# Order of the weight pieces, of one subtraction and of nine transposes at the ends of the quarters in a fused attention and two-expert-layer kernel

## What was changed

Four things are changed. The pieces of the weights are loaded and split in another order, and GpSimd's wait for the first quarter's normalised input stands before the split of the first output piece. GpSimd makes the lower half of the hidden tile for every tile, the last of a quarter included, which VectorE made. The scaling of the next quarter's input (X) moves from one place (30) to the next (31), where its split (XS) is. The attention of quarters 2 and 3 runs inside the layer's quarters 1 and 2; the nine transposes of its first pair of heads, which stood just ahead of that, between O of tile 10 and O of tile 11 of the layer's quarters 0 and 1, move into it, to the usual places 0 and 1.

```diff
--- before.py
+++ after.py
@@ -186,7 +186,6 @@
         s_xn, s_xh, s_xl = sem("s_xn"), sem("s_xh"), sem("s_xl")
         s_g, s_vv = sem("s_g"), sem("s_vv")
         s_silu, s_h, s_hh, s_hl = sem("s_silu"), sem("s_h"), sem("s_hh"), sem("s_hl")
-        s_hld = sem("s_hld")
         s_o, s_of = sem("s_o"), sem("s_of")
         s_x2 = sem("s_x2")
         s_x2h, s_x2l = sem("s_x2h"), sem("s_x2l")
@@ -231,14 +230,6 @@
         def wait_three(eng, done, i, f, each=1):
             wait_pair(eng, done, i, f, each, NSETS)
 
-        def wait_lower(eng, n):
-
-            i, f = divmod(n, FT)
-            if f == FT - 1:
-                eng.wait_ge(s_hld, i + 1)
-            else:
-                eng.wait_ge(s_hl, (FT - 1) * i + f + 1)
-
         def st_mid(i, f):
             return st_mids[f % NSETS if i == 0 else 0]
 
@@ -277,7 +268,8 @@
 
         CONST_T, CONST_BIAS, CONST_S, CONST_ALL = 6, 9, 15, 25
         PW = FF // NQ
-        PIECES = [(m, g) for g in range(NQ) for m in ("gate", "val", "out")]
+        PIECES = [("gate", 0), ("val", 0), ("gate", 1), ("out", 0), ("val", 1), ("out", 1),
+                  *((m, g) for g in range(2, NQ) for m in ("gate", "val", "out"))]
         EARLY = 4
         HI = {"gate": wgh, "val": wvh, "out": woh}
         LO = {"gate": wgl, "val": wvl, "out": wol}
@@ -319,8 +311,7 @@
         AT[STEP * NP].append(("N", 0))
         AT.setdefault(STEP * NP + 2, []).append(("SS", 0))
         AT.setdefault(STEP * NP + 4, []).append(("R", 0))
-        AT.setdefault(STEP * NP + 6, []).append(("X", 0))
-        AT.setdefault(3 * (FT - 2) + 1, []).append(("XS", 0))
+        AT.setdefault(3 * (FT - 2) + 1, []).extend([("X", 0), ("XS", 0)])
 
 
         FIRST = [(name, int(f)) for name, f in
@@ -355,8 +346,6 @@
                                 yield step, i + 1, pair
                         if 3 * f + sub == STEP * NP + 1 and i + 2 < NQ:
                             yield "C", i + 2, 0
-                        if 3 * f + sub == 3 * (FT - 2) + 2 and i + 2 < NQ:
-                            yield "AHEAD", i + 2, 0
 
         block = ctx.enter_context(nc.Block())
 
@@ -516,7 +505,6 @@
             piece_arrived(pool, n)
             if n < NPIECE and PIECES[n] == ("out", 0):
                 pool.wait_ge(s_exc, 2 * APARTS)
-            if n == EARLY - 1:
                 pool.wait_ge(s_xl, KT)
 
             pool.tensor_scalar(hi, stage_view(n % 2, *shape), 0.0, 1.0, ALU.add, ALU.mult).then_inc(s_whi, 1)
@@ -587,8 +575,7 @@
 
             for name, i, f in events():
                 if name == "V":
-                    if f < FT - 1:
-                        hidden_lo(FT * i + f)
+                    hidden_lo(FT * i + f)
                     if i == 0 and f < NPIECE - EARLY:
                         split(pool, EARLY + f)
                     if i == NQ - 1 and f < NE:
@@ -708,7 +695,7 @@
                         act.activation(act_sb[:, n % 2, :], act_sb[:, n % 2, :], ACT.Silu).then_inc(s_silu, 1)
                         continue
                     act.wait_ge(s_g, n + 1)
-                    wait_lower(act, n - 2)
+                    act.wait_ge(s_hl, n - 1)
                     act.activation(act_sb[:, n % 2, :], hid_ps[0][:, :], ACT.Silu).then_inc(s_silu, 1)
                 elif name == "V":
                     n = FT * i + f
@@ -924,7 +911,7 @@
                     if f == 0:
                         dve.wait_ge(s_rinv, 1)
                     if f >= 2:
-                        wait_lower(dve, f - 2)
+                        dve.wait_ge(s_hl, f - 1)
                     dve.tensor_tensor(act_sb[:, f % 2, :], hid_ps[0][:, :], r_first, ALU.mult).then_inc(s_gr, 1)
                 elif name == "O" and f == FT - 1 and i == 0:
                     for m in range(KT):
@@ -940,10 +927,6 @@
                     dve.wait_ge(s_vv, n + 1)
                     dve.tensor_tensor(act_sb[:, n % 2, :], hid_ps[1][:, :], act_sb[:, n % 2, :], ALU.mult
                                       ).then_inc(s_h, 1)
-                    if f == FT - 1:
-                        dve.wait_ge(s_hh, n + 1)
-                        dve.tensor_tensor(hid_lo[:, n % 2, :], act_sb[:, n % 2, :], hid_hi[:, n % 2, :].bitcast(F32),
-                                          ALU.subtract).then_inc(s_hld, 1)
                     if i == NQ - 1 and f == 2:
                         normalise_probs()
                     if i == NQ - 1 and f == FT - 1:
@@ -1001,14 +984,11 @@
             pe.wait_ge(s_const, CONST_T)
             for name, i, f in events():
                 u = NP * i + f
-                if name in ("T", "TQ") and i >= 2 and f == 0:
-                    continue
-                if name in ("T", "TK", "TQ", "AHEAD", "S", "KV", "Y"):
+                if name in ("T", "TK", "TQ", "S", "KV", "Y"):
                     n = PAIR_ORDER[f]
                     _, k_dm, q_dm, k_sm, sc_sb, banks, y_bank = own_of(i, f)
-                if name in ("T", "TK", "TQ", "AHEAD"):
-                    todo = {"AHEAD": ((0, a_tm, 1, s_ta), (1, k_tm, 2, s_tk), (2, q_tm, 0, s_tq)),
-                            "T": ((0, a_tm, 1, s_ta), (1, k_tm, 2, s_tk))[:2 if i else 1],
+                if name in ("T", "TK", "TQ"):
+                    todo = {"T": ((0, a_tm, 1, s_ta), (1, k_tm, 2, s_tk))[:2 if i else 1],
                             "TK": ((1, k_tm, 2, s_tk),), "TQ": ((2, q_tm, 0, s_tq),)}[name]
                     for which, tm, bank, done in todo:
                         if which and i == 0 and f < 2:
@@ -1120,7 +1100,7 @@
                                                   for j in range(KT)]).then_inc(s_vv, 1)
                 elif name == "O":
                     n = FT * i + f
-                    wait_lower(pe, n)
+                    pe.wait_ge(s_hl, n + 1)
                     if i == 0:
                         pe.wait_ge(s_wlo, piece_of(f, "out"))
                     for m in range(KT):
```

## The computation

```python
def _attn_ref(q, k, v, alpha):                 # (2, 8, 768, 48) each
    for t in range(S):
        state = alpha[:, :, t, :, None] * state + np.einsum('bhd,bhe->bhde', k[:, :, t], v[:, :, t])
        y[:, :, t] = np.einsum('bhd,bhde->bhe', q[:, :, t], state)
    return y

def _moe_ref(x, w_gate, w_val, w_out, rms_g):  # x (1536, 384), d_ff 1536
    rms = np.sqrt(np.mean(x * x, axis=-1, keepdims=True) + 1e-06)
    xn = x / rms * rms_g
    g = xn @ w_gate
    silu = g * (1.0 / (1.0 + np.exp(-g)))
    val = xn @ w_val
    return (silu * val @ w_out)

def _moe2_ref(x, domain_probs, w1, w2):        # 4 experts, 384 -> 1024 -> 384
    p = domain_probs / (domain_probs.sum(-1, keepdims=True) + 1e-09)
    for e in range(E):
        h = np.maximum(x @ w1[e], 0.0)
        out += p[:, e:e + 1] * (h @ w2[e])
    return out
```

## Where the time went without the edit

| | |
|---|---|
| median of 3 runs | 741.49 us (740.93 to 742.57) |
| profiled execution: its time, its span | 741.49 us, 739.4 us |
| granted TensorE clock, mean | 0.991 of full speed |
| TensorE busy | 721.6 us (98%), 4410 matmuls |
| VectorE busy | 271.5 us (37%) |
| ScalarE busy | 178.0 us (24%) |
| GpSimd busy | 202.4 us (27%) |
| DMA | 34.84 MB, 71630 packets |
| chain that ended last | TensorE 92%, SyncE's queue 3%, DMA 2%, GpSimd 1% |

### Its profile

One profiled execution on the slowest core, in us unless ns is written; L12 is line 12 of the kernel. 1 busy time (PEld: TensorE's weight loads), 2 busy tenths in 40 slices (PEclk: granted clock), 3 DMA queues, 4 the chain that ended last, 5 costly groups with the idle time before them and its releaser, 6 DMA issues.

```text
span 739.4 us, 11794 instructions
## 1 busy us (share of the span) xinstructions
PE 721.6 (98%) x4410; PEld 703.7 (95%) x4410; DVE 271.5 (37%) x509; ACT 178.0 (24%) x350; POOL 202.4 (27%) x195
## 2 busy tenths in 40 slices
PE   5889999999999999999999999999999999999998
PEld 4689999999999999999999999999999999999997
DVE  6665656655465544121221222122222222221222
ACT  3832234222522252231111111111111111111111
POOL 3467751121111117829810046000081000000000
PEclk9899999999999999999999999999999999999999
DMA  8893361004101002200410014000030000000000
GB/s 187 209 190 89 83 139 23 9 1 98 32 6 46 1 2 65 86 22 1 128 43 0 0 43 129 0 0 0 0 121 7 0 0 0 0 32 0 32 32 32
DMA packets 71630, 34.84 MB, mean 47 GB/s; under 512 B 53808, under 2 KB 70576, under 8 KB 71600
## 3 DMA queue, kind: packets, MB, share of 16 engines
q1 hardware_dynamic: 71600, 34.44, 18.7%
HBM read 31.48 MB, written 2.36 MB: 46 GB/s over the span
## 4 chain that ended last, share of the span: by engine, by line
PE 92%; SPq 3%; DMA 2%; POOL 1%; ACT 0%; issue 0%; DVE 0%; DVEq 0%
PE hid_ps L985 16%; PE hid_ps L987 16%; PE hid_ps L986 16%; PE out_ps L992 13%; PE out_ps L993 12%; PE out_ps L994 12%; SPq L378 2%; PE at_ps L1030 2%; PE at_ps L1044 1%; PE at_ps L1076 1%; PE at_ps L1069 1%; PE at_ps L1054 1%; DMA stage<-in_moe_w_out_dram 1%; DMA alpha_all<-in_alpha_dram 1%; SPq L387 1%; DMA stage<-in_moe_w_gate_dram 1%
## 5 line engine op out<-in xcount | busy, mean ns | idle before, releaser
L964 DVE SCALAR_TENSOR_TENSOR hid_lo<-hid_ps,hid_hi 128x384 fp32r<-128x384 f32 x128 | 71.3, 557 | 283.7 <-ACT hid_hi L737 283.7
L737 ACT ACTIVATE hid_hi<-hid_ps 128x384 fp32r<-128x384 f32 x128 | 62.8, 490 | 338.0 <-PE hid_ps L987 338.0
L585 POOL TENSOR_TENSOR hid_lo<-act_sb,hid_hi 128x384 fp32r<-128x384 f32 x44 | 44.8, 1017 | 173.8 <-ACT hid_hi L718 173.8
L992 PE MATMUL out_ps<-w2h_odd,hid_hi 128*128 128x384 f32 x192 | 64.9, 338 | 0.0
L992 PE MATMUL out_ps<-w2h_even,hid_hi 128*128 128x384 f32 x192 | 64.9, 338 | 0.0
L993 PE MATMUL out_ps<-w2l_odd,hid_hi 128*128 128x384 f32 x192 | 64.9, 338 | 0.0
L993 PE MATMUL out_ps<-w2l_even,hid_hi 128*128 128x384 f32 x192 | 64.9, 338 | 0.0
L994 PE MATMUL out_ps<-w2h_odd,hid_lo 128*128 128x384 f32 x192 | 64.8, 338 | 0.0
L994 PE MATMUL out_ps<-w2h_even,hid_lo 128*128 128x384 f32 x192 | 64.8, 337 | 0.0
L985 PE MATMUL hid_ps<-x2h,w1h_even 128*128 x192 | 64.4, 335 | 0.3 <-DVE x2l L953 0.3
L987 PE MATMUL hid_ps<-x2h,w1l_odd 128*128 x192 | 64.4, 335 | 0.0
(11 more groups left out here) (197 smaller groups left out, 1485.5 us busy)
## 6 DMA issues: line engine op xcount, KB each, us to landing
stage<-in_moe_w_dram SPq DMA_DIRECT2D x32, 384.0 KB, 3.1
alpha_all<-in_alpha_dram SPq DMA_DIRECT2D x8, 288.0 KB, 5.5
stage<-in_moe_w_out_dram SPq DMA_DIRECT2D x4, 576.0 KB, 4.0
stage<-in_moe_w_gate_dram SPq DMA_DIRECT2D x8, 216.0 KB, 4.1
stage<-in_moe_w_val_dram SPq DMA_DIRECT2D x8, 216.0 KB, 4.4
a_tm<-in_alpha_dram SPq DMA_DIRECT2D x9, 192.0 KB, 3.5
k_tm<-in_k_dram SPq DMA_DIRECT2D x9, 192.0 KB, 3.8
q_tm<-in_q_dram SPq DMA_DIRECT2D x9, 192.0 KB, 3.8
```

The source lines that it names most:

```text
L585: pool.tensor_tensor(hid_lo[:, n % 2, :], act_sb[:, n % 2, :], hid_hi[:, n % 2, :].bitcast(F32), ALU.subtract).then_inc(s_hl, 1)
L737: act.activation(hid_hi[:, f % 2, :], hid_ps[f % 2][:, :], ACT.Relu).then_inc(s_eh, 1)
L964: dve.scalar_tensor_tensor(out=hid_lo[:, f % 2, :], in0=hid_ps[f % 2][:, :], scalar=0.0, in1=hid_hi[:, f % 2, :].bitcast(F32), op0=ALU.max ...
L992: pe.matmul(dst, ah, bh, start=first, stop=False)
```

## Measured

The kernel now needs 0.56% more time.

The changed kernel took 745.15 us (median of 8 runs, 743.55 to 746.92) beside 741.21 us for the kernel before (8 runs, 739.05 to 742.57). The ratio is 1.0056, with a 95% interval of 1.0039 to 1.0074: by the ratio 4.2 us slower, between 2.9 and 5.5 us (the two medians lie 3.9 us apart).

What follows compares the result with a forecast made beforehand. TensorE, busy 98% of the span, was taken to set the end almost everywhere, so only its added waits count: 741.5 + 2.6 (quarter ends) + 0.4 (scaling the input), rounded down to 744.4 us, range 742.8 to 745.8 us.

Steps and rivals of the forecast that it cites:

- the two ends without transposes: Quarter boundaries where TensorE already waits 0.3 us for VectorE's subtraction: GpSimd's slower one adds 0.42 us each.
- a hole that stays as a wait: Two boundaries losing their nine transposes: about 0.9 us wait each; transposes cost 0.98 us again later, about 0.9 us each.
- The forecast of 2.6 us for all four ends: Quarter ends together: 0.42 us each at two boundaries, about 0.9 us each at the two that lose transposes.
- an input that is ready a little late: Next quarter's scaled input, just ready for its first product: 0 to 0.3 us lost at each of three boundaries.
- the swap of two weight pieces: At the start, same-size piece, one issue in place of four: difference taken as nothing, 1 us either way.
- the strongest way to the other side: First output piece lands so early that the start's 2.2 us wait vanishes: 741.9 us, not measurably slower.

## Looking back

### Why the forecast was right in direction and short in size

Stages are timed here between starts of one row that every hidden tile has once, VectorE's multiplication of gate and value (`DVE act_sb<-hid_ps,act_sb`). Quarters and tiles are counted from 0, so tile 11 is the last of a quarter.

**The main cause.** The change made the step before the last output product of each quarter slower and took away the work that filled it. With only these two parts changed (GpSimd instead of VectorE for the last lower half, and nine transposes no longer done ahead of that product) the kernel took 745.32 us, a ratio of 1.0052 to the kernel before; the whole change measured 1.0056. The last output product of a quarter directly follows the one before it, and its input passes through VectorE, ScalarE and the subtraction in a row. Before, TensorE waited 0.3 us twice there; changed, it waited four times, 4.0 us in all. Counted from the third hidden tile to the last, where profiles can be compared closely, these two parts cost 3.8 of the 4.65 us; the other 0.9 us came from moving the scaling of the next input (the changed kernel with the scaling in its old place took 744.05 us, a ratio of 1.0050, and needed 272.33 instead of 273.21 us in this stretch).

**The subtraction on GpSimd: right mechanism, wrong at two of the four ends.** The forecast charged 0.42 us, the difference of the two durations (0.57 and 0.99 us), at the two ends without transposes, and at the two others counted on the transposes alone. With only this part changed the kernel took 742.67 us, a ratio of 1.0023, 1.7 us. At the end of quarter 0 the step to the next hidden tile grew from 6.82 to 7.32 us although the transposes were still there. The reason is in the rows: VectorE's scaling of the next input stood ahead of the last hidden tile (4.79 us from tile 10 to 11, and 4.35 us once it was moved), so the tile came late and the transposes were over before GpSimd was. At the end of quarter 1 they did cover it, but for 0.07 us. At the end of quarter 2 the step grew by 0.49 us, about as forecast, but a further 0.33 us was lost ahead of it, in which VectorE stood idle for a reason that is open.

At the end of quarter 3 nothing was lost. The output product came 0.49 us later (2.24 instead of 1.75 us after the last hidden tile's row), but what follows it, the first expert product, had waited for VectorE in the kernel before:

```profile
332.29 0.44 PE L985 MATMUL hid_ps<-x2h,w1h_even 128*128 x1 [0.28 <-DVE x2l L953]
332.57 0.34 PE L986 MATMUL hid_ps<-x2l,w1h_even 128*128 x1
```

Its second matmul started 4.14 us after the last hidden tile's row before, and 4.15 us after it in the changed kernel:

```profile
339.02 0.40 PE L968 MATMUL hid_ps<-x2h,w1h_even 128*128 x1
339.26 0.34 PE L969 MATMUL hid_ps<-x2l,w1h_even 128*128 x1
```

So one of the forecast's 0.42 us was not there at all, and covered up part of what the others lacked.

**The transposes: right mechanism, term too small.** The forecast said that they would leave a hole that stays as a wait and cost their 0.98 us again later, 0.9 us net at each of two boundaries. The wait did stay (1.2 and 0.8 us with both parts changed). The transposes themselves took 1.00 us in their new place: the gate product of the third hidden tile started 5.41 instead of 4.41 us after the first hidden tile's row. But the stretch grew by 1.17 us (7.83 to 9.00 us), and the other 0.17 us is a wait further on. VectorE's decay scan, a reciprocal of 2.55 us and two products depend on the transposes and stand ahead of the second hidden tile's multiplication, which came 6.44 instead of 5.08 us after the first one's. TensorE's value product of the third tile overwrites what this multiplication reads (changed kernel, quarter 2):

```profile
213.91 0.55 DVE L928 TENSOR_TENSOR act_sb<-hid_ps,act_sb 128x384 f32<-128x384 f32 x1
...
214.29 0.34 PE L970 MATMUL hid_ps<-xn_hi,wgl 128*128 128x384 f32 x1
...
214.51 0.44 PE L968 MATMUL hid_ps<-xn_hi,wvh 128*128 128x384 f32 x1
...
214.79 0.34 PE L969 MATMUL hid_ps<-xn_lo,wvh 128*128 128x384 f32 x1
```

The multiplication ends at 214.46 us and the product starts at 214.51 us; the two steps of 0.22 and 0.28 us are 0.17 us each where nothing is waited for. With both parts changed these two ends cost 1.67 and 1.22 us where 0.9 us each was forecast. Removing the transposes alone measured 1.0028, 2.1 us. The forecast of 2.6 us for all four ends was 3.9 us by the run with both parts.

**Scaling the input beside GpSimd: the lateness foreseen, the contention not.** The forecast allowed 0.4 us in all, for an input that is ready a little late. By the stages of the two profiles the loss is 0.9 us: 0.54 us at each of three boundaries, less 0.43 and 0.34 us that the earlier last tile gives back at two of them (the 0.34 us is the unexplained idle time of VectorE, which is gone in the changed kernel). The 0.54 us have two parts. The late input is one, 0.26 us at each boundary: VectorE's last subtraction for it ends at 203.90 us, and the next quarter's first gate product starts 0.32 instead of 0.17 us after the matmul before it, its second 0.28 us later (changed kernel):

```profile
202.41 1.49 DVE L907 TENSOR_TENSOR xn_lo<-x_nrm,xn_hi 128x384 fp32r<-128x384 f32 x3
...
203.63 0.34 PE L977 MATMUL out_ps<-hid_hi,wol 128*128 128x384 f32 x1
...
203.95 0.44 PE L968 MATMUL hid_ps<-xn_hi,wgh 128*128 128x384 f32 x1
```

Contention is the other part, which the forecast did not have: the output product starts 2.52 us after the last hidden tile's row instead of 2.24 us. GpSimd's subtraction took 1.29 us beside the scaling and 1.0 us in the fourth quarter, where nothing is scaled; one of VectorE's three scaling operations took 1.36 us instead of 0.61:

```profile
L895 DVE SCALAR_TENSOR_TENSOR x_nrm<-x_raw,gcol,rms x9: 609/614/1355, 123.2 to 278.7; 128x384 f32<-128x384 f32 x9
```

(changed kernel, the scaling line: duration in ns, least, median, most). The durations are lengthened singly and not all by a share, which fits one engine waiting for the other. The longer scaling (2.41 instead of 1.68 us) also delays the input, so that contention may well be behind the first part too; no run separates them. The Trainium skill, page "SBUF — State Buffer", section "Who interferes with whom", states that a VectorE instruction with two SBUF inputs contends with a GpSimd instruction that reads SBUF; both of these are such, and this trace agrees. Putting the scaling back changed the ratio only from 1.0056 to 1.0050, which the times alone can't tell apart; the 0.9 us rests on the rows.

**The start: rightly taken as nothing.** The forecast gave the swap of two weight pieces no effect, with 1 us either way, and the strongest way to the other side was that the start's wait would vanish. The profile of the changed kernel seems to say the reverse, since this wait grew from 2.2 to 4.9 us. It isn't the cause: the new order alone measured 1.0004 (0.9993 to 1.0016), with a wait of 3.1 us, and the change without the new order measured 1.0055. Of the 2.7 us by which the wait grew, 1.4 us are TensorE's earlier arrival (at 49.66 instead of 51.05 us); the subtraction itself came 1.3 us later, and in the run with the new order alone it came 0.9 us earlier than before. Of the 6.8 us between the two profiled spans (739.4 and 746.2 us) 2.0 us lie before the third hidden tile; that is the scatter of the start, and the medians of 8 runs differ by 3.9 us.

**The sum.** From the third hidden tile to the last one the changed kernel needs 273.21 us and the kernel before 268.56, 4.65 us more; from the last hidden tile to the end of the program it is 0.1 us more. That makes 4.8 us by the profiles, within the 2.9 to 5.5 us by the times. The forecast had 3.0 us and rounded to 744.4 us, 0.75 us under the measured median. It is closer than its terms were: the first three ends together and the scaling were all forecast too low, and only the last end, where 0.42 us was charged and 0.01 us lost, was too high. That this error ran the other way was luck.

### What to carry to other kernels

Look for the products whose inputs pass through three engines with only one product to hide behind: there the extra time of a slower engine counts in full (0.5 us at two ends here), unless the work behind the product waits for something else anyway (0.01 us at the last end) or independent work fills the wait (0.07 us). Such work costs little in front of them (0.0 and 0.42 us here, against 1.17 us elsewhere). Price such a part from both ends, what its place costs now and what it costs in the new place, and don't take its own duration for either: follow also what other engines do with its results. Compare stages between profiles by the start of one row that every tile has; a wait that grows in the list may only mean that the waiting engine came earlier.

### What the hardware showed that was not expected

A wait at the start took TensorE's clock with it. The windows of the changed kernel (us, TensorE busy and matmuls, granted clock, DMA share, GB/s):

```profile
48.00:51.00 3.00, 1.66 (x11) 1.00 1.21 195
51.00:54.00 3.00, 0.00 (x0) 0.78 0.65 120
54.00:57.00 3.00, 2.43 (x8) 0.50 0.60 197
57.00:60.00 3.00, 3.00 (x12) 0.58 0.09 11
60.00:63.00 3.00, 3.00 (x27) 1.00 0.77 186
```

After 4.9 us without a matmul the granted clock was 0.50, the lower level of 1.2 GHz, and back at 1.00 from 60 us on. In the kernel before, after a wait of 2.2 us, the same windows from 54 us show 0.58 and 0.85; in the changed kernel with the scaling of the input in its old place the wait was 1.4 us, the clock stayed at 1.00, and the second to the third hidden tile took 3.95 us instead of 9.68. Of these 5.7 us, 3.5 us are the longer wait itself; the rest came with the lower clock. So the start alone moves a profile by several microseconds: the third hidden tile's row begins between 58.1 and 61.9 us in the eight profiles. The waits of about 1 us at the ends of the quarters did not lower the clock: it is 1.00 in the changed kernel from 122 to 130, from 199 to 208 and from 276 to 286 us, and the step from the first to the second tile behind them, without transposes, is 3.12 us in quarter 3 of the changed kernel as before. The Trainium skill, page "TensorE: Matmul & The Clock Gate", Part 1, describes the throttled clock as the default state that activity releases; this trace agrees.
